# Token blocks of 512 columns with a last one of 384, in place of twelve of 502, in an attention and two-MLP kernel

## The chip, the cores and the metric

The kernel runs on one core of a Trainium2 chip. The metric is the device time of one execution in microseconds (us), taken as the median of several runs. The engines are TensorE (PE for its matrix passes, PEld for the loads of its stationary operand), VectorE (DVE), ScalarE (ACT), GpSimd (POOL) and SyncE (SP), whose queue issues all the DMAs here.

## The reference

6016 tokens of 256 channels. The first part is attention across channels, so its matrix of weights `a` is only 256 x 256; two MLPs of 2048 hidden units follow, with different activations.

```python
qn = q / (norm(q, axis=1) + 1e-06)          # norms over the 6016 tokens, per channel
kn = k / (norm(k, axis=1) + 1e-06)
s = kn.T @ qn / tau                         # 256 x 256
a = softmax(s)                              # over the last axis, +1e-9 in the denominator
x = v @ a                                   # 6016 x 256
h = x @ w_in;   x = (h * clip(h + 3, 0, 6) / 6) @ w_out      # 256 -> 2048 -> 256
h = x @ w2_in;  out = (relu(h) * relu(h)) @ w2_out           # 256 -> 2048 -> 256
```

## The kernel before

**Ahead of the main loop.** q and k come in 13 chunks; PE sums `k.T q` over 47 groups of 128 tokens (line 348) with plain fp32 matmuls, which the trace shows as two passes each. ACT and DVE build the sums of squares meanwhile. ACT makes the rounded copy `wi_hi` of w_in (line 458). Then comes the softmax on ACT and DVE, during which PE runs ten matmuls of 128 columns on a tile of ones (`keep_warm(WARM_SOFTMAX)`, line 330), then four transposes (line 360), then the product `aw = a @ w_in`, eight pieces of 512 columns with six passes each. So v is never multiplied by `a` itself: the first MLP's weights are `aw`.

**Three passes.** All products from there on are made in fp32r on operands that are split into a high and a low part: `three_passes` (lines 366 to 368) issues hi x hi, hi x lo and lo x hi, one matmul each, and every matmul is preceded by a load of its 128 x 128 stationary operand. "Pass" below means one such matmul.

**Main loop.** Tokens lie on the free axis, in NBLK = 12 blocks of TB = 502 columns (6024 columns for 6016 tokens). A block goes through two stages, A (first MLP) and C (second MLP), each of HT = 16 tiles of 128 hidden units. A tile needs `make` (six passes into PSUM bank H0 + f % 4), `relu` on ACT (line 508), `gate` on DVE (line 631 or 634), `high` on ACT (line 518), `low_part` on DVE (line 549), and `use` (six passes that add the tile's share to the output banks). PE runs `make` LAG = 4 tiles ahead of `use`. That gives 12 x 2 x 16 x 12 = 4608 passes, all 502 columns wide.

**Order.** The order is written out by hand. `tile_at` sets it: A of blocks 0 and 1, then a hardware loop (`Fori`) of TURNS = 10 turns, each C of block n and A of block n + 2, then C of blocks 10 and 11 written out. At some tiles ACT and DVE also do an extra (`extras`): split a block of v, split the output y1 of A for use by C, or copy the output y2 of C for its store. SP loads v and stores y2 in the same order. A's output has one pair of banks (Y1), so `use` of a block's first A tile waits until the block before is split (`y1_split`); between blocks 0 and 1 nothing lies in between.

**Memory.** The tiles u, g_hi, g_lo are four slots of TB x 4 = 2008 bytes each in a partition, and v_hi, y1_hi and their low parts two such slots, so slots after the first start at multiples of 2008 bytes. The pieces of `wi_hi` that the product `aw` streams are 2048 bytes long and start at multiples of 2048.

**End.** After the last pass ACT and DVE copy one half of the last output each (lines 535 and 659), and two DMAs store the halves.

Of the kernel before, what the change touches and what calls it, by code (L numbers as in the profile page):

```python
# [26 lines left out]
P = 128  # L27
# [3 lines left out]
ACT = mybir.ActivationFunctionType  # L31
AX_X = mybir.AxisListType.X

TB = 502
QK_CHUNKS = [2] + [4] * 10 + [3, 2]
SQ = 4
SUMS_AT = 44
WARM_START, WARM_SOFTMAX = 4, 10
LAG = 4
HB = 4  # L40
GB = 4
UB = 4
# [4 lines left out]
def attention_mlp_mlp(nc: bass.Bass, q: bass.AP, k: bass.AP, v: bass.AP, tau: bass.AP, w_in: bass.AP,  # L47
# [8 lines left out]
    NT = 2 * HT * NBLK  # L56
    PER = 2 * HT
    LOOP0 = PER
    TURNS = NBLK - 2
    TAIL0 = LOOP0 + PER * TURNS  # L60
    assert sum(QK_CHUNKS) == RG and CT == 2 and v.shape[0] == NBLK and NT - TAIL0 == PER
    assert PER % HB == 0 and PER % GB == 0 and PER % UB == 0


    def tile_at(t):
        if t < LOOP0:
            return "A", t // HT, t % HT
        if t < TAIL0:
            turn, p = divmod(t - LOOP0, PER)
            return ("C", turn, p) if p < HT else ("A", turn + 2, p - HT)  # L70
        p = t - TAIL0
        return "C", NBLK - 2 + p // HT, p % HT

    def at(n, i, per=PER):

# [2 lines left out]
    with ExitStack() as ctx:  # L78
# [52 lines left out]
        ident = sb("ident", [P, P], F32)  # L131
        tau_sb = sb("tau_sb", [P, 1], F32)
        rtau = sb("rtau", [P, 1], F32)
        norms = sb("norms", [P, C + CT], F32)
        kscale = sb("kscale", [P, CT], F32)
        s_sb = sb("s_sb", [P, CT, C], F32)
        top = sb("top", [P, CT], F32)
# [77 lines left out]
        def extras(f):  # L215
            if f < LOOP0:
                if 2 <= f < 2 + 2 * (NPIECE - WOUT_PIECES) and f % 2 == 0:
                    yield "w", WOUT_PIECES + (f - 2) // 2
                if f == 11:
                    yield "v", 1  # L220
                if f == HT + LAG - 1:
                    yield "y1", 0
            elif f < TAIL0:
                turn, p = divmod(f - LOOP0, PER)
                if p == 2:
                    yield "v", turn + 2
                if p == HT - 1:
                    yield "y1", turn + 1
                if p == HT + 5:
                    yield "y2", turn  # L230
            else:
                if f == TAIL0 + 5:
                    yield "y1", NBLK - 1
                if f == TAIL0 + HT + 5:
                    yield "y2", NBLK - 2

        def y1_parts(blk):
# [14 lines left out]
        def _(sp):  # L252
# [14 lines left out]
            def load_v(blk, i):  # L267
                sp.wait_ge(v_split, at(blk, i, 1))
                src = v[blk] if i is None else v[bass.ds(i + blk, 1)].rearrange("a p k n -> p (a k) n")
                sp.dma_start(v_raw[:, :, :], src).then_inc(v_in, 16)  # L270

            def store_y2(blk, i):
                sp.wait_ge(y2_copied, at(blk + 2, i, 1))
# [9 lines left out]
            with sp.Fori(0, TURNS) as i:  # L283
                load_v(2, i)
                store_y2(0, i)
            store_y2(NBLK - 2, None)
            sp.wait_ge(y2_copied, NBLK + 1)
            sp.dma_start(out[NBLK - 1, :, 0, :], v_raw[:, 0, :]).then_inc(last_out, 16)
            sp.wait_ge(last_half, 1)
            sp.dma_start(out[NBLK - 1, :, 1, :], v_raw[:, 1, :]).then_inc(last_out, 16)  # L290

            sp.wait_ge(y2_free, 16 * NBLK)
            sp.wait_ge(last_out, 32)
# [32 lines left out]
        def _(pe):  # L326
# [9 lines left out]
            for c, n in enumerate(QK_CHUNKS):  # L336
# [15 lines left out]
                    if r == WI_ROWS - 1:  # L352
                        last.then_inc(scores_past, 1)
                r0 += n
            keep_warm(WARM_SOFTMAX)

            for m in range(CT):
                pe.wait_ge(exp_done, m + 1)
# [22 lines left out]
            def make(f, i):  # L381

                kind, blk, ht = tile_at(f)
                if f >= HB:
                    pe.wait_ge(g_ready, at(f - HB + 1, i))
                if kind == "A" and ht == 0:
                    pe.wait_ge(v_split, at(blk + 1, i, 1))
                if f < HT and f % (512 // P) == 0:

                    pe.wait_ge(aw_split, 1 + max(n for n in range(NAW) if aw_piece(n)[0] == f * P))  # L390
                if f < HB:
                    pe.wait_ge(aw_split, (f - AW0) % 8 + 1)
# [5 lines left out]
                x_hi, x_lo = v_parts(blk) if kind == "A" else y1_parts(blk if i is None else 0)  # L398
                for kt in range(CT):
                    cols = slice(ht * P, (ht + 1) * P)  # L400
                    last = three_passes(ps[:, H0 + f % HB, 0:TB], hi[:, kt, cols], lo[:, kt, cols],
                                        x_hi[:, kt, :], x_lo[:, kt, :], kt == 0, kt == CT - 1)
                last.then_inc(h_ready, 1)

            def use(t, i):
# [8 lines left out]
                if kind == "C" and ht == 0 and t == TAIL0 + HT:  # L414
# [4 lines left out]
                bank = Y1 if kind == "A" else y2_bank(blk if i is None else 0)  # L419
                for m in range(CT):  # L420
                    cols = slice(m * P, (m + 1) * P)
                    last = three_passes(ps[:, bank + m, 0:TB], hi[:, ht, cols], lo[:, ht, cols],
                                        g_hi[:, t % GB, :], g_lo[:, t % GB, :], ht == 0, ht == HT - 1)
# [20 lines left out]
        def _(act):  # L444
# [25 lines left out]
            def extra(what, n, i):  # L470
# [2 lines left out]
                    nc.scalar.activation(piece(n)[1], stage(n), ACT.Copy).then_inc(w_hi_ready, 1)  # L473
                if what == "v":
                    act.wait_ge(v_in, at(16 * (n + 1), i, 16))
                    nc.scalar.activation(v_parts(n)[0][:, :, :], v_raw[:, :, :], ACT.Copy).then_inc(v_hi_ready, 1)
                if what == "y1":

                    act.wait_ge(g_used, at(HT if n == 0 else PER * n, i))
                    dst = y1_parts(n if i is None else 0)[0]  # L480
                    nc.scalar.activation(dst[:, :, :], ps[:, Y1:Y1 + CT, 0:TB], ACT.Copy,  # L481
                                         scale=1.0 / 6.0).then_inc(y1_hi_ready, 1)
                if what == "y2":
                    act.wait_ge(g_used, at(LOOP0 + HT + PER * n, i))
# [16 lines left out]

            def relu(f, i):

                kind, _, _ = tile_at(f)
                act.wait_ge(h_ready, at(f + 1, i))
                if f >= UB:
                    act.wait_ge(g_split, at(f - UB + 1, i))
                nc.scalar.activation(u[:, f % UB, :], ps[:, H0 + f % HB, 0:TB], ACT.Relu,  # L508
                                     bias=3.0 if kind == "A" else 0.0).then_inc(u_ready, 1)
                for what, n in extras(f):  # L510
                    extra(what, n, i)

            def high(t, i):

                act.wait_ge(g_ready, at(t + 1, i))
                if t >= GB:
                    act.wait_ge(g_used, at(t - GB + 1, i))
                nc.scalar.activation(g_hi[:, t % GB, :], u[:, t % UB, :], ACT.Copy).then_inc(g_hi_ready, 1)  # L518

            def step(t, i=None):  # L520
                if t + 1 < NT:
# [10 lines left out]
                step(t)  # L532

            act.wait_ge(first_half_done, 1)
            nc.scalar.activation(v_raw[:, 0, :], ps[:, Y1, 0:TB], ACT.Copy).then_inc(y2_copied, 1)


        @block.vector
        def _(dve):
# [58 lines left out]
            def extra(what, n, i):  # L598
# [4 lines left out]
                if what == "v":  # L603
                    dve.wait_ge(v_hi_ready, at(n + 1, i, 1))
                    hi, lo = v_parts(n)
                    low(lo[:, :, :], v_raw[:, :, :], hi[:, :, :]).then_inc(v_split, 1)
                if what == "y1":
                    dve.wait_ge(y1_hi_ready, at(n + 1, i, 1))
                    hi, lo = y1_parts(n if i is None else 0)
                    nc.vector.scalar_tensor_tensor(out=lo[:, :, :], in0=ps[:, Y1:Y1 + CT, 0:TB], scalar=1.0 / 6.0,  # L610
                                                   in1=hi[:, :, :].bitcast(F32), op0=ALU.mult,
                                                   op1=ALU.subtract).then_inc(y1_split, 1)

            extra("v", 0, None)
# [9 lines left out]

            def gate(f, i):

                kind, _, _ = tile_at(f)
                dve.wait_ge(u_ready, at(f + 1, i))
                h = ps[:, H0 + f % HB, 0:TB]
                if kind == "A":  # L630
                    ins = nc.vector.scalar_tensor_tensor(out=u[:, f % UB, :], in0=u[:, f % UB, :], scalar=6.0,  # L631
                                                         in1=h, op0=ALU.min, op1=ALU.mult)
                else:
                    ins = nc.vector.scalar_tensor_tensor(out=u[:, f % UB, :], in0=h, scalar=0.0,  # L634
                                                         in1=u[:, f % UB, :], op0=ALU.max, op1=ALU.mult)
# [4 lines left out]
            def low_part(t, i):  # L640
                dve.wait_ge(g_hi_ready, at(t + 1, i))
                low(g_lo[:, t % GB, :], u[:, t % UB, :], g_hi[:, t % GB, :]).then_inc(g_split, 1)

            def step(t, i=None):
                if t + 1 < NT:
# [10 lines left out]
                step(t)  # L656

            dve.wait_ge(g_used, NT)
            nc.vector.tensor_copy(v_raw[:, 1, :], ps[:, Y1 + 1, 0:TB]).then_inc(last_half, 1)  # L659


# [26 lines left out]
```

## Time and profile before

| | us |
|---|---|
| device time, median of 3 runs | 1127.64 (1125.78 to 1127.75) |
| profiled execution: span from first to last instruction | 1124.0 |
| PE busy | 1114.9 (99%) |
| DVE busy, ACT busy | 578.0 (51%), 505.7 (45%) |

The device time of the profiled execution itself is not given; its span lies 3.6 us below the median, and that is what lies around the span. A pass shows as about 0.39 us in a timeline because passes overlap; what one costs is the distance from its start to the next start.

### The profile page before, as it was taken

What the parts mean: (1) busy time and instruction counts of PE and PEld (TensorE: products, weight loads), DVE (VectorE), ACT (ScalarE), POOL (GpSimd) and SP (SyncE); (2) the same over time, 40 slices, a digit from 0 to 9 for tenths busy, and PEclk for the clock granted to TensorE, in tenths of its full rate; (3) what the DMA queues carried; (4) which work ended last, traced back from release to release, by engine and by line L of the source; (5) the groups of instructions that cost most, each with busy time, mean ns of one, the idle gap of its engine ahead of it and who ended that gap; (6) DMA issues with size and microseconds to landing.
All of it is one profiled execution on the core that took longest, in us unless ns stands there. A gap on an engine that the chain in (4) does not pass through costs nothing.

```text
span 1124.0 us, 13582 instructions
## 1 busy us (share of the span) xinstructions
PE 1114.9 (99%) x4882; PEld 921.3 (82%) x4882; DVE 578.0 (51%) x846; ACT 505.7 (45%) x865; POOL 0.8 (0%) x7
## 2 busy tenths in 40 slices
PE   8999999999999999999999999999999999999998
PEld 7888788888888888888888888888888888888887
DVE  6886445454454444544545445544445445454443
ACT  6675444444443444434444444444444444443443
POOL 0000000000000000000000000000000000000000
PEclk9999999999999999999999999999999999999999
DMA  9641000100100100100000010010010010000000
GB/s 359 249 150 38 1 1 1 37 0 0 37 0 0 37 0 0 37 0 0 13 23 0 0 37 0 0 37 0 0 37 0 0 37 0 0 18 1 0 19 19
DMA packets 13393, 33.28 MB, mean 30 GB/s; under 512 B 1216, under 2 KB 5568, under 8 KB 13376
## 3 DMA queue, kind: packets, MB, share of 16 engines
q1 hardware_dynamic: 13376, 33.05, 8.3%
q8 instruction: 11, 0.18, 0.1%
q14 instruction: 6, 0.05, 0.0%
HBM read 26.88 MB, written 6.17 MB: 29 GB/s over the span
## 4 chain that ended last, share of the span: by engine, by line
PE 98%; DVE 1%; DMA 1%; ACT 0%; SPq 0%; issue 0%
PE ps L368 32%; PE ps L366 32%; PE ps L367 32%; PE ps L348 3%; DMA k_sb<-in_k 1%; DVE norms L579 0%; DVE y_lo L610 0%; ACT y_hi L481 0%; DVE s_sb L584 0%; DVE top L587 0%; SPq L257 0%; DVE v_raw L659 0%; ACT s_sb L467 0%; DVE aT_lo L549 0%; PE ps L342 0%
## 5 line engine op out<-in xcount | busy, mean ns | idle before, releaser
L508 ACT ACTIVATE u<-ps 128x502 f32<-128x502 f32 x384 | 226.6, 590 | 589.1 <-PE ps L368 589.1
L634 DVE SCALAR_TENSOR_TENSOR u<-ps,u 128x502 f32<-128x502 f32 x192 | 130.7, 681 | 267.5 <-ACT u L508 267.4
L549 DVE TENSOR_TENSOR g_lo<-u,g_hi 128x502 fp32r<-128x502 f32 x384 | 258.8, 674 | 8.2 <-ACT g_hi L518 8.2
L631 DVE SCALAR_TENSOR_TENSOR u<-u,ps 128x502 f32<-128x502 f32 x192 | 130.1, 678 | 240.8 <-ACT u L508 240.0
L518 ACT ACTIVATE g_hi<-u 128x502 fp32r<-128x502 f32 x384 | 236.7, 616 | 0.3 <-PE ps L368 0.3
L368 PE MATMUL ps<-g_hi,w2o_lo 128*128 128x502 f32 x384 | 152.0, 396 | 0.0
L368 PE MATMUL ps<-g_hi,wo_lo 128*128 128x502 f32 x384 | 151.5, 394 | 0.0
L366 PE MATMUL ps<-g_hi,wo_hi 128*128 128x502 f32 x384 | 149.7, 390 | 1.0 <-DVE y_lo L610 1.0
L366 PE MATMUL ps<-v_hi,aw_hi 128*128 128x502 f32 x384 | 150.7, 392 | 0.0
L368 PE MATMUL ps<-v_hi,aw_lo 128*128 128x502 f32 x384 | 150.5, 392 | 0.0
L367 PE MATMUL ps<-g_lo,w2o_hi 128*128 128x502 f32 x384 | 150.4, 392 | 0.0
L367 PE MATMUL ps<-v_lo,aw_hi 128*128 128x502 f32 x384 | 150.3, 391 | 0.0
L366 PE MATMUL ps<-g_hi,w2o_hi 128*128 128x502 f32 x384 | 150.2, 391 | 0.0
L367 PE MATMUL ps<-g_lo,wo_hi 128*128 128x502 f32 x384 | 150.0, 391 | 0.0
L366 PE MATMUL ps<-y_hi,w2i_hi 128*128 128x502 f32 x352 | 138.0, 392 | 0.0
L368 PE MATMUL ps<-y_hi,w2i_lo 128*128 128x502 f32 x352 | 137.1, 389 | 0.0
L367 PE MATMUL ps<-y_lo,w2i_hi 128*128 128x502 f32 x352 | 137.0, 389 | 0.0
L367 PEld LDWEIGHTS ps<-v_lo,aw_hi 128*128 128x128 f32 x384 | 73.2, 191 | 15.6
L366 PEld LDWEIGHTS ps<-g_hi,wo_hi 128*128 128x128 f32 x384 | 72.4, 188 | 16.6 <-issue 1.5
L367 PEld LDWEIGHTS ps<-g_lo,w2o_hi 128*128 128x128 f32 x384 | 72.6, 189 | 16.1
L366 PEld LDWEIGHTS ps<-v_hi,aw_hi 128*128 128x128 f32 x384 | 72.8, 189 | 15.4
L367 PEld LDWEIGHTS ps<-g_lo,wo_hi 128*128 128x128 f32 x384 | 72.4, 189 | 15.8
(79 smaller groups left out, 845.4 us busy)
## 6 DMA issues: line engine op xcount, KB each, us to landing
v_raw<-in_v SPq DMA_DIRECT2D x12, 502.0 KB, 3.7
out_y<-y_sb SPq DMA_DIRECT2D x11, 502.0 KB, 3.3
q_sb<-in_q SPq DMA_DIRECT2D x10, 512.0 KB, 11.4
k_sb<-in_k SPq DMA_DIRECT2D x10, 512.0 KB, 12.5
w_raw<-in_w_out SPq DMA_DIRECT2D x8, 512.0 KB, 6.4
wi_raw<-in_w_in SPq DMA_DIRECT2D x4, 512.0 KB, 13.3
w_raw<-in_w_in SPq DMA_DIRECT2D x4, 512.0 KB, 4.3
q_sb<-in_q SPq DMA_DIRECT2D x2, 256.0 KB, 8.8
```

The costliest lines, as they stand in the source:

```text
L348: last = nc.tensor.matmul(ps[:, SC + m, 0:C], k_sb[:, r, m * P:(m + 1) * P], q_sb[:, r, :], start=(r == 0), stop=(r == RG - 1))
L366: nc.tensor.matmul(dst, w_hi, x_hi, start=first, stop=False)
L367: nc.tensor.matmul(dst, w_hi, x_lo, start=False, stop=False)
L368: return nc.tensor.matmul(dst, w_lo, x_hi, start=False, stop=final)
L508: nc.scalar.activation(u[:, f % UB, :], ps[:, H0 + f % HB, 0:TB], ACT.Relu, bias=3.0 if kind == "A" else 0.0).then_inc(u_ready, 1)
L518: nc.scalar.activation(g_hi[:, t % GB, :], u[:, t % UB, :], ACT.Copy).then_inc(g_hi_ready, 1)
L549: return nc.vector.tensor_tensor(out_, in_, hi.bitcast(F32), ALU.subtract)
L631: ins = nc.vector.scalar_tensor_tensor(out=u[:, f % UB, :], in0=u[:, f % UB, :], scalar=6.0, in1=h, op0=ALU.min, op1=ALU.mult)
L634: ins = nc.vector.scalar_tensor_tensor(out=u[:, f % UB, :], in0=h, scalar=0.0, in1=u[:, f % UB, :], op0=ALU.max, op1=ALU.mult)
```

## The change

TB becomes 512, so blocks 0 to 10 hold 512 tokens and block 11 the other 384 (`LAST`). All slots become 2048 bytes. `cols_of` gives a block's width, and every instruction on block 11 works on 384 columns. TURNS becomes 9, since the loop's last turn now holds A of the narrow block and is written out behind the loop; the order of tiles and extras stays. The matmuls during the softmax become twelve fp32r passes on `wi_hi`, behind a wait for its four copies. `norms` moves into the free end of the q and k area.

```diff
-TB = 502
+TB = 512
-WARM_START, WARM_SOFTMAX = 4, 10
+WARM_START = 4
+WARM_SOFTMAX = (512, 512, 512, 512, 384, 384, 384, 256, 256, 256, 128, 128)
-    TURNS = NBLK - 2
+    TURNS = NBLK - 3
+    LAST = NTOK - (NBLK - 1) * TB
-        p = t - TAIL0
-        return "C", NBLK - 2 + p // HT, p % HT
+        n, ht = divmod(t - TAIL0, HT)
+        return (("C", NBLK - 3), ("A", NBLK - 1), ("C", NBLK - 2), ("C", NBLK - 1))[n] + (ht,)
+    def cols_of(blk, i=None):
+        return LAST if i is None and blk == NBLK - 1 else TB
-        norms = sb("norms", [P, C + CT], F32)
+        norms = in_arena("norms", [P, C + CT], F32, 2 * RG * C * 4)
-            keep_warm(WARM_SOFTMAX)
+            pe.wait_ge(wi_hi_ready, NWI)
+            for n in WARM_SOFTMAX:
+                nc.tensor.matmul(ps[:, WARM, 0:n], wi_hi[:, 1, 0:P], wi_hi[:, 0, 0:n], start=True, stop=True)
...
+                w = cols_of(blk, i)
-                    last = three_passes(ps[:, H0 + f % HB, 0:TB], hi[:, kt, cols], lo[:, kt, cols],
-                                        x_hi[:, kt, :], x_lo[:, kt, :], kt == 0, kt == CT - 1)
+                    last = three_passes(ps[:, H0 + f % HB, 0:w], hi[:, kt, cols], lo[:, kt, cols],
+                                        x_hi[:, kt, 0:w], x_lo[:, kt, 0:w], kt == 0, kt == CT - 1)
...
-                nc.scalar.activation(u[:, f % UB, :], ps[:, H0 + f % HB, 0:TB], ACT.Relu,
+                nc.scalar.activation(u[:, f % UB, 0:w], ps[:, H0 + f % HB, 0:w], ACT.Relu,
...
-            nc.vector.tensor_copy(v_raw[:, 1, :], ps[:, Y1 + 1, 0:TB]).then_inc(last_half, 1)
+            nc.vector.tensor_copy(v_raw[:, 1, 0:LAST], ps[:, Y1 + 1, 0:LAST]).then_inc(last_half, 1)
```

On PE, between the scores and the product `aw` (ps is PSUM, wi_hi the rounded copy of w_in, aT_hi and aT_lo the transposed softmax), there stood before:

```order
L348 MATMUL ps<-q_sb,k_sb 128x256 x6
L330 MATMUL ps<-ones 128x128 x10
L360 MATMUL ps<-ident,s_sb 128x128 x4
L366 MATMUL ps<-wi_hi,aT_hi 128x512
L367 MATMUL ps<-wi_lo,aT_hi 128x512
L368 MATMUL ps<-wi_hi,aT_lo 128x512
```

and now:

```order
L363 MATMUL ps<-q_sb,k_sb 128x256 x6
L372 MATMUL ps<-wi_hi 128x512 x4
L372 MATMUL ps<-wi_hi 128x384 x3
L372 MATMUL ps<-wi_hi 128x256 x3
L372 MATMUL ps<-wi_hi 128x128 x2
L377 MATMUL ps<-ident,s_sb 128x128 x4
```

The ten fp32 matmuls on ones became twelve fp32r passes of falling width at the same place; nothing else moved.

On PE, where `make` goes over from block 10 to block 11 in stage C near the end (g is a tile of block 10 that `use` reads, v_hi and v_lo hold block 11's input to C), there stood before:

```order
L366 MATMUL ps<-g_hi,w2o_hi 128x502
L367 MATMUL ps<-g_lo,w2o_hi 128x502
L368 MATMUL ps<-g_hi,w2o_lo 128x502
L366 MATMUL ps<-v_hi,w2i_hi 128x502
L367 MATMUL ps<-v_lo,w2i_hi 128x502
L368 MATMUL ps<-v_hi,w2i_lo 128x502
```

and now:

```order
L383 MATMUL ps<-g_hi,w2o_hi 128x512
L384 MATMUL ps<-g_lo,w2o_hi 128x512
L385 MATMUL ps<-g_hi,w2o_lo 128x512
L383 MATMUL ps<-v_hi,w2i_hi 128x384
L384 MATMUL ps<-v_lo,w2i_hi 128x384
L385 MATMUL ps<-v_hi,w2i_lo 128x384
```

The passes are the same ones in the same order; only their widths changed. In all there are 11 x 384 = 4224 passes of 512 columns and 384 of 384 columns, 4608 as before.

## Rows read from the trace of the kernel before

**Rows 1.** The page: span, busy time by engine, granted clock, chain by engine.

```profile
span 1124.0 us, 13582 instructions
PE 1114.9 (99%) x4882; PEld 921.3 (82%) x4882; DVE 578.0 (51%) x846; ACT 505.7 (45%) x865; POOL 0.8 (0%) x7
...
PEclk9999999999999999999999999999999999999999
...
PE 98%; DVE 1%; DMA 1%; ACT 0%; SPq 0%; issue 0%
```

**Rows 2.** Windows, PE: stretch and length, busy (passes), clock, DMA share, GB/s.

```profile
53.20:63.27 10.07, 10.07 (x45) 1.00 0.33 108
...
300.00:400.00 100.00, 100.00 (x439) 1.00 0.03 11
```

**Rows 3.** Timeline of PE, 512-wide passes of `aw`: start, length, line, names, shape.

```profile
53.20 0.40 PE L366 MATMUL ps<-wi_hi,aT_hi 128*128 128x512 f32 x1
53.43 0.39 PE L367 MATMUL ps<-wi_lo,aT_hi 128*128 128x512 f32 x1
53.66 0.39 PE L368 MATMUL ps<-wi_hi,aT_lo 128*128 128x512 f32 x1
...
63.51 0.39 PE L366 MATMUL ps<-v_hi,aw_hi 128*128 128x502 f32 x1
```

**Rows 4.** Timeline where A of block 1 follows A of block 0.

```profile
113.94 0.39 PE L367 MATMUL ps<-v_lo,aw_hi 128*128 128x502 f32 x1
...
114.17 0.40 PE L368 MATMUL ps<-v_hi,aw_lo 128*128 128x502 f32 x1
...
115.61 0.46 PE L366 MATMUL ps<-g_hi,wo_hi 128*128 128x502 f32 x1 [1.05 <-DVE y_lo L610]
```

**Rows 5.** Timeline of the end.

```profile
1115.90 0.68 DVE L549 TENSOR_TENSOR g_lo<-u,g_hi 128x502 fp32r<-128x502 f32 x1 [0.17 <-ACT g_hi L518]
...
1116.57 0.39 PE L367 MATMUL ps<-g_lo,w2o_hi 128*128 128x502 f32 x1
...
1119.96 0.59 ACT L535 ACTIVATE v_raw<-ps 128x502 f32<-128x502 f32 x1 [4.10 <-PE ps L368]
...
1120.21 0.39 PE L368 MATMUL ps<-g_hi,w2o_lo 128*128 128x502 f32 x1
...
1120.64 0.68 DVE L659 COPY v_raw<-ps 128x502 f32<-128x502 f32 x1 [4.06 <-PE ps L368]
```

**Rows 6.** Timeline of the softmax.

```profile
48.79 2.39 PE L330 MATMUL ps<-ones 128*128 128x128 f32 x20
...
51.02 0.38 PE L360 MATMUL ps<-ident,s_sb 128*128 128x128 f32 x2
51.34 0.19 ACT L467 ACTIVATION_READ_ACCUMULATOR s_sb<-s_sb,top 128x1 f32 x1
...
51.86 0.43 DVE L549 TENSOR_TENSOR aT_lo<-ps,aT_hi 128x256 fp32r<-128x256 f32 x1 [0.96 <-ACT aT_hi L490]
...
52.43 0.47 PE L366 MATMUL ps<-wi_hi,aT_hi 128*128 128x512 f32 x1 [0.41 <-DVE aT_lo L549]
```

**Rows 7.** The copies of w_in, one line's instructions: ns min/median/max, first and last start.

```profile
L458 ACT ACTIVATE wi_hi<-wi_raw x4: 1040/1050/1059, 37.8 to 41.1; 128x1024 fp32r<-128x1024 f32 x4
```

**Rows 8.** Timeline of PEld, the first two fp32r loads.

```profile
52.40 0.19 PEld L366 LDWEIGHTS ps<-wi_hi,aT_hi 128*128 128x128 f32 x1 [0.62 <-issue]
52.51 0.19 PEld L367 LDWEIGHTS ps<-wi_lo,aT_hi 128*128 128x128 f32 x1
```

**Rows 9.** The chain that ended last, in order of time: start, length, what.

```profile
8.96 36.53 PE ps L348 x168
...
204.99 0.26 PE ps L368
215.97 0.26 PE ps L368
```

**Rows 10.** DMA issues of the outputs: count, KB each, us to landing.

```profile
out_y<-y_sb SPq DMA_DIRECT2D x11, 502.0 KB, 3.3
...
out_y<-v_raw SPq DMA_DIRECT2D x2, 251.0 KB, 2.1
```

More of the change, by code:

```diff
@@ L58, in attention_mlp_mlp @@
     LOOP0 = PER
-    TURNS = NBLK - 2
+    TURNS = NBLK - 3
+    LAST = NTOK - (NBLK - 1) * TB
     TAIL0 = LOOP0 + PER * TURNS
-    assert sum(QK_CHUNKS) == RG and CT == 2 and v.shape[0] == NBLK and NT - TAIL0 == PER
+    assert sum(QK_CHUNKS) == RG and CT == 2 and v.shape[0] == NBLK and NT - TAIL0 == 2 * PER and LAST % 2 == 0
     assert PER % HB == 0 and PER % GB == 0 and PER % UB == 0
@@ L231, in extras @@
             else:
-                if f == TAIL0 + 5:
+                if f == TAIL0 + 2:
+                    yield "v", NBLK - 1
+                if f == TAIL0 + HT - 1:
+                    yield "y1", NBLK - 2
+                if f == TAIL0 + HT + 5:
+                    yield "y2", NBLK - 3
+                if f == TAIL0 + 2 * HT + 5:
                     yield "y1", NBLK - 1
-                if f == TAIL0 + HT + 5:
+                if f == TAIL0 + 3 * HT + 5:
                     yield "y2", NBLK - 2
@@ L269, in load_v @@
                 src = v[blk] if i is None else v[bass.ds(i + blk, 1)].rearrange("a p k n -> p (a k) n")
-                sp.dma_start(v_raw[:, :, :], src).then_inc(v_in, 16)
+                w = cols_of(blk, i)
+                sp.dma_start(v_raw[:, :, 0:w], src[:, :, 0:w]).then_inc(v_in, 16)
             def store_y2(blk, i):
@@ L285, in _ @@
                 store_y2(0, i)
+            load_v(NBLK - 1, None)
+            store_y2(NBLK - 3, None)
             store_y2(NBLK - 2, None)
             sp.wait_ge(y2_copied, NBLK + 1)
-            sp.dma_start(out[NBLK - 1, :, 0, :], v_raw[:, 0, :]).then_inc(last_out, 16)
+            sp.dma_start(out[NBLK - 1, :, 0, 0:LAST], v_raw[:, 0, 0:LAST]).then_inc(last_out, 16)
             sp.wait_ge(last_half, 1)
-            sp.dma_start(out[NBLK - 1, :, 1, :], v_raw[:, 1, :]).then_inc(last_out, 16)
+            sp.dma_start(out[NBLK - 1, :, 1, 0:LAST], v_raw[:, 1, 0:LAST]).then_inc(last_out, 16)
             sp.wait_ge(y2_free, 16 * NBLK)
@@ L398, in make @@
                 x_hi, x_lo = v_parts(blk) if kind == "A" else y1_parts(blk if i is None else 0)
+                w = cols_of(blk, i)
                 for kt in range(CT):
                     cols = slice(ht * P, (ht + 1) * P)
-                    last = three_passes(ps[:, H0 + f % HB, 0:TB], hi[:, kt, cols], lo[:, kt, cols],
-                                        x_hi[:, kt, :], x_lo[:, kt, :], kt == 0, kt == CT - 1)
+                    last = three_passes(ps[:, H0 + f % HB, 0:w], hi[:, kt, cols], lo[:, kt, cols],
+                                        x_hi[:, kt, 0:w], x_lo[:, kt, 0:w], kt == 0, kt == CT - 1)
                 last.then_inc(h_ready, 1)
@@ L413, in use @@
                     pe.wait_ge(y1_split, at(blk, i, 1))
-                if kind == "C" and ht == 0 and t == TAIL0 + HT:
+                if kind == "C" and ht == 0 and t == TAIL0 + 3 * HT:
                     pe.wait_ge(y1_split, NBLK)
@@ L419, in use @@
                 bank = Y1 if kind == "A" else y2_bank(blk if i is None else 0)
+                w = cols_of(blk, i)
                 for m in range(CT):
                     cols = slice(m * P, (m + 1) * P)
-                    last = three_passes(ps[:, bank + m, 0:TB], hi[:, ht, cols], lo[:, ht, cols],
-                                        g_hi[:, t % GB, :], g_lo[:, t % GB, :], ht == 0, ht == HT - 1)
+                    last = three_passes(ps[:, bank + m, 0:w], hi[:, ht, cols], lo[:, ht, cols],
+                                        g_hi[:, t % GB, 0:w], g_lo[:, t % GB, 0:w], ht == 0, ht == HT - 1)
                     if t == NT - 1 and m == 0:
@@ L475, in extra @@
                     act.wait_ge(v_in, at(16 * (n + 1), i, 16))
-                    nc.scalar.activation(v_parts(n)[0][:, :, :], v_raw[:, :, :], ACT.Copy).then_inc(v_hi_ready, 1)
+                    w = cols_of(n, i)
+                    nc.scalar.activation(v_parts(n)[0][:, :, 0:w], v_raw[:, :, 0:w], ACT.Copy).then_inc(v_hi_ready, 1)
                 if what == "y1":
@@ L480, in extra @@
                     dst = y1_parts(n if i is None else 0)[0]
-                    nc.scalar.activation(dst[:, :, :], ps[:, Y1:Y1 + CT, 0:TB], ACT.Copy,
+                    w = cols_of(n, i)
+                    nc.scalar.activation(dst[:, :, 0:w], ps[:, Y1:Y1 + CT, 0:w], ACT.Copy,
                                          scale=1.0 / 6.0).then_inc(y1_hi_ready, 1)
@@ L502, in relu @@
             def relu(f, i):
-                kind, _, _ = tile_at(f)
+                kind, blk, _ = tile_at(f)
+                w = cols_of(blk, i)
                 act.wait_ge(h_ready, at(f + 1, i))
@@ L513, in high @@
             def high(t, i):
+                w = cols_of(tile_at(t)[1], i)
                 act.wait_ge(g_ready, at(t + 1, i))
@@ L517, in high @@
                     act.wait_ge(g_used, at(t - GB + 1, i))
-                nc.scalar.activation(g_hi[:, t % GB, :], u[:, t % UB, :], ACT.Copy).then_inc(g_hi_ready, 1)
+                nc.scalar.activation(g_hi[:, t % GB, 0:w], u[:, t % UB, 0:w], ACT.Copy).then_inc(g_hi_ready, 1)
             def step(t, i=None):
@@ L534, in _ @@
             act.wait_ge(first_half_done, 1)
-            nc.scalar.activation(v_raw[:, 0, :], ps[:, Y1, 0:TB], ACT.Copy).then_inc(y2_copied, 1)
+            nc.scalar.activation(v_raw[:, 0, 0:LAST], ps[:, Y1, 0:LAST], ACT.Copy).then_inc(y2_copied, 1)
         @block.vector
@@ L605, in extra @@
                     hi, lo = v_parts(n)
-                    low(lo[:, :, :], v_raw[:, :, :], hi[:, :, :]).then_inc(v_split, 1)
+                    w = cols_of(n, i)
+                    low(lo[:, :, 0:w], v_raw[:, :, 0:w], hi[:, :, 0:w]).then_inc(v_split, 1)
                 if what == "y1":
@@ L609, in extra @@
                     hi, lo = y1_parts(n if i is None else 0)
-                    nc.vector.scalar_tensor_tensor(out=lo[:, :, :], in0=ps[:, Y1:Y1 + CT, 0:TB], scalar=1.0 / 6.0,
-                                                   in1=hi[:, :, :].bitcast(F32), op0=ALU.mult,
+                    w = cols_of(n, i)
+                    nc.vector.scalar_tensor_tensor(out=lo[:, :, 0:w], in0=ps[:, Y1:Y1 + CT, 0:w], scalar=1.0 / 6.0,
+                                                   in1=hi[:, :, 0:w].bitcast(F32), op0=ALU.mult,
                                                    op1=ALU.subtract).then_inc(y1_split, 1)
@@ L625, in gate @@
             def gate(f, i):
-                kind, _, _ = tile_at(f)
+                kind, blk, _ = tile_at(f)
+                w = cols_of(blk, i)
                 dve.wait_ge(u_ready, at(f + 1, i))
-                h = ps[:, H0 + f % HB, 0:TB]
+                h, r = ps[:, H0 + f % HB, 0:w], u[:, f % UB, 0:w]
                 if kind == "A":
-                    ins = nc.vector.scalar_tensor_tensor(out=u[:, f % UB, :], in0=u[:, f % UB, :], scalar=6.0,
-                                                         in1=h, op0=ALU.min, op1=ALU.mult)
-                else:
-                    ins = nc.vector.scalar_tensor_tensor(out=u[:, f % UB, :], in0=h, scalar=0.0,
-                                                         in1=u[:, f % UB, :], op0=ALU.max, op1=ALU.mult)
+                    ins = nc.vector.scalar_tensor_tensor(out=r, in0=r, scalar=6.0, in1=h, op0=ALU.min, op1=ALU.mult)
+                else:
+                    ins = nc.vector.scalar_tensor_tensor(out=r, in0=h, scalar=0.0, in1=r, op0=ALU.max, op1=ALU.mult)
                 ins.then_inc(g_ready, 1)
@@ L640, in low_part @@
             def low_part(t, i):
+                w = cols_of(tile_at(t)[1], i)
                 dve.wait_ge(g_hi_ready, at(t + 1, i))
-                low(g_lo[:, t % GB, :], u[:, t % UB, :], g_hi[:, t % GB, :]).then_inc(g_split, 1)
+                low(g_lo[:, t % GB, 0:w], u[:, t % UB, 0:w], g_hi[:, t % GB, 0:w]).then_inc(g_split, 1)
             def step(t, i=None):
```

## The prediction

> **What bounds the kernel now.** I read the page first. PE is busy 99% of a span of 1124.0 us and makes 98% of the chain that ended last, while DVE and ACT are busy 51% and 45%; the granted clock is full, the level of 2.4 GHz, in all forty slices [rows 1]. So the time is the number of PE passes times what one costs, plus a short start and end. Next come the distances between starts in PE's timeline. The first 502-wide pass starts at 63.51 and the last at 1120.21 [rows 3, 5]: 4607 distances in 1056.70 us. One of them holds the only visible wait: from 114.17 to 115.61 PE waited for the split of block 0, 1.44 us where its neighbour took 0.23, so 1.21 us extra [rows 4]. The rest is 1055.49 / 4607 = **0.2291 us per 502-wide pass**. The window from 300 to 400 agrees roughly: 439 passes in 100 us, one or two of them cut by its edges [rows 2].
>
> At full clock 502 columns, one in each period of 2.4 GHz, would take 0.2092 us, so a pass costs 0.0199 us more than its columns. Other engines don't make this: DVE's last tile work starts at 1115.90 and takes 0.68, ACT's next work is at 1119.96, and from 1116.57 to 1120.21 PE goes through 16 distances in 3.64 us, 0.2275 each [rows 5].
>
> The view that decides the case is the product `aw` ahead of the loop. It is the same `three_passes` in fp32r, with a load ahead of each pass, but 512 wide and on operands that start at multiples of 2048 bytes. From 53.20 to 63.51 there are 45 such distances, 10.31 us or **0.2291 us per 512-wide pass** [rows 3], with DMA traffic at 108 GB/s beside it, where the loop has 11 [rows 2]. So in this trace a 512-wide pass on aligned slots costs what a 502-wide one costs on slots of 2008 bytes. The ten columns are free there.
>
> **The change part by part.**
>
> *4224 passes become 512 wide.* By the nearest rows, 0.2291 against 0.2291: no change. The bounds: the three passes of a group differ (0.23 each in the timeline to two digits [rows 3]; the widest mean I would accept from that spread is 0.0015 to either side), which is 4224 x 0.0015 = 6.3 us to either side. I take 0, since the `aw` passes are of the same kind, slot and width as the new ones. The far end, 0.0042 us more each, is a rival below.
>
> *384 passes become 384 wide.* The trace has no fp32r pass of that width. Bounded from two sides: in proportion to columns, 0.2291 x 384/512 = 0.1718; or only the 128 columns' own time falls away, 0.2291 - 128/2400 = 0.1758. I take the middle, 0.1738, because nothing tells the two apart. The saving is 384 x (0.2291 - 0.1738) = **21.2 us**, with 20.5 and 22.0 as ends. The whole gain therefore comes from the last block, which carries 118 columns fewer, while the other eleven carry 10 more each at no cost.
>
> Could a narrow pass be held up by its own load? The second fp32r load starts 0.11 us after the first [rows 8], below 0.17, so loads can follow one another faster than narrow passes would. Would ACT or DVE be late? A narrow step of 12 passes is 2.09 us. For 502 columns the two DVE operations take 0.68 each by the rows of that width [rows 5], 1.36 together and less at 384, and ACT is busy less than DVE [rows 1]. In the wide blocks a step stays near 2.75 us and both engines' work grows by 2%. They have cover; without it their excess over a step would be paid 16 times per stage.
>
> *Warm-up in the softmax.* Ten fp32 matmuls are 20 passes from 48.79 to 51.02, 2.23 us [rows 6]. The new ones take 4 x 0.229 + 3 x 0.172 = 1.43 us, and the five smaller ones between their columns at full clock, 0.43 us, and the width-independent worst, say 0.217 each as the 256-wide fp32 passes take (36.53 us for 168 [rows 9]), 1.09: 1.86 to 2.52 us in all. The wait ahead of them costs nothing: the last copy of w_in starts at 41.1 and takes 1.06 [rows 7]. Behind them on PE stand the transposes. If they are early, ACT's second exponential ends only at 51.53 [rows 6] and the split and the first `aw` pass at 52.43 stay: no gain. If they are 0.29 us late, the chain through ACT and DVE slips by at most that. I take 0 and keep 0 to +0.3. The clock has nothing to win here, as it is already full through the softmax and behind it [rows 1, 2].
>
> *The order and the wait between A of blocks 0 and 1.* Nothing is reordered; the loop's last turn is only written out. The 1.21 us wait follows two copies that grow 2%, about 0.04 us. `norms` moves to another address: 0. Loads of v and stores of y2 grow 2% and lie wholly beside PE.
>
> *The end.* DVE's last copy takes 0.68 us for 502 columns, and a split of 256 columns takes 0.43 [rows 5, 6], so 384 columns take about 0.56: -0.12. The last store falls from 251 to 192 KB. 502 KB land in 3.3 us and 251 in 2.1 [rows 10], which gives 0.0048 us per KB: -0.28.
>
> Sum: 0 - 21.2 + 0 + 0.04 - 0.4 = **-21.6 us**. The span goes from 1124.0 to 1102.4. The profiled execution's own device time is not given, so I set the 3.6 us between its span and the median as unchanged: 1127.6 - 21.6 = **1106.0 us**.
>
> **The rivals.**
>
> *Columns cost full price.* Here the extra 0.0199 us is a fixed part of each loop pass, and the `aw` passes are quicker for a reason of their own. Then a 512-wide pass takes 0.2333 and a 384-wide one 0.1799: 4224 x 0.0042 = +17.7, 384 x -0.0492 = -18.9, and the end -0.4. The time is 1126.0, no change that counts; only eight columns of padding are saved. For it: the spread from pass to pass is larger than the 0.0042 at stake. Against it: 45 aligned passes in a row, beside denser work on the other engines, average the same as the loop.
> The Trainium skill, page "TensorE: Matmul & The Clock Gate", section "Wait — 56ns, not 53.3ns?", states a rule of this shape: warm back-to-back matmuls start N / 2.4 + about 2.5 ns apart. That would be 211.7 ns for 502 columns, 215.8 for 512 and 162.5 for 384, and a change of -1.3 us over the 4608 passes. The trace disagrees with its level (229.1 ns for 502 and for 512 alike), so I give the shape a small chance.
>
> *Narrow passes are no cheaper.* If something other than columns sets the pace at 0.229 (which 502 and 512 being equal would also fit), only the end gains: 1127.2. Against it: 20 fp32 passes of 128 columns, each with its load, ran 0.11 apart [rows 6].
>
> *Slower: the long passes multiply.* The chain shows 72 single pieces of 0.26 us between loop passes, at places that repeat from turn to turn [rows 9]; by all distances of the timeline there are 144 in the 4608. Each costs about 0.026 above the mean. With every slot at the same offset, what causes them could strike one pass in four in place of one in thirty-two: 4224 x 0.25 x 0.026 = +27.5 us, so 1133.5. It decides from a share of 21.6 / (4224 x 0.026) = 20%. Against it: none of the 45 aligned distances is as long.
>
> That the change doesn't do what it says is ruled out by the listing of PE's instructions, where the widths stand.
>
> **How the numbers follow.** The forecast, with the wide pass within 0.0015 of 0.2291, has 0.71 and its own range is 1099 to 1113. A wide pass somewhat dearer, up to 0.2325 (1113 to 1120), has 0.07; a wide pass cheaper than 0.2276 has 0.04, half of it above 1097. Full-price columns have 0.10, narrow passes no cheaper 0.03, and multiplied long passes 0.05. The range from 1097 to 1120 holds 0.71 + 0.07 + 0.02 = 0.80. About 0.2%, 2.3 us, is what a measurement of this kernel can tell from no change. Faster by more: 0.71 + 0.07 + 0.04 = 0.82; within: 0.10 + 0.03 = 0.13; slower: 0.05.
>
> **What would show it.** Right: in the middle of the loop starts stay 0.229 apart; in C of block 11 they are 0.172 to 0.176 apart; the last pass starts near 1098.9; the transposes and the first `aw` pass stay at about 51.0 and 52.4; the wait between A of blocks 0 and 1 stays near 1.2. The prediction is wrong if the loop's distance is 0.233 (columns at full price), if the narrow ones stay at 0.229, or if pieces of 0.26 fill the chain.

## The result

The changed kernel takes 1095.62 us (median of 4 runs, 1093.79 to 1096.83) against 1126.88 before (1125.78 to 1127.75). The ratio is 0.9723 with an interval of 0.971 to 0.9735: 31 us faster, where 21.6 were forecast. The direction held. The time lies just below the stated range, and one term of the sum was far off.

The page of the changed kernel, its head, answers to [rows 1]:

```profile
span 1095.0 us, 13452 instructions
...
PE 1085.6 (99%) x4874; PEld 911.0 (83%) x4874; DVE 575.7 (53%) x846; ACT 505.0 (46%) x865; POOL 0.8 (0%) x7
```

PE is still busy 99% of the span, and nothing else has become the bound. So the change is in what a pass costs. The next rows are PE's timeline of the changed kernel (start, length, line, names, shape): in the loop, in the last block, and the first pass of the loop.

```profile
65.94 0.40 PE L383 MATMUL ps<-v_hi,aw_hi 128*128 128x512 f32 x1
...
300.11 0.39 PE L384 MATMUL ps<-g_lo,wo_hi 128*128 128x512 f32 x1
300.33 0.39 PE L385 MATMUL ps<-g_hi,wo_lo 128*128 128x512 f32 x1
300.56 0.39 PE L383 MATMUL ps<-g_hi,wo_hi 128*128 128x512 f32 x1
300.79 0.39 PE L384 MATMUL ps<-g_lo,wo_hi 128*128 128x512 f32 x1
...
1086.61 0.33 PE L383 MATMUL ps<-g_hi,w2o_hi 128*128 128x384 f32 x1
...
1091.64 0.34 PE L385 MATMUL ps<-g_hi,w2o_lo 128*128 128x384 f32 x1
```

From 1086.61 to 1091.64 lie 29 distances of narrow passes, 0.1734 us each; over all 383 of them the timeline gives 0.1736. For the wide ones a window from 200 to 900 us counts best. Its columns are length, busy time (passes), granted clock, DMA share and GB/s. A recorded pass is 0.39 us long and counts if it touches the window, so one pass costs 700.39 / count. First the kernel before, then the changed one:

```profile
200.00:900.00 700.00, 700.00 (x3057) 1.00 0.04 12
```

```profile
200.00:900.00 700.00, 700.00 (x3090) 1.00 0.03 12
```

That is 229.1 ns per 502-wide pass before and **226.7 ns per 512-wide pass** now. Passes with ten more columns became cheaper. In this window single distances are 226 or 227 ns now, and averaged by slot and by kind of pass they agree to 0.1 ns; before, they spread from 220 to 256 ns. The long pieces of [rows 9] are gone from the loop.

The sum over the loop: before, first to last pass 63.51 to 1120.21 [rows 3, 5], 1056.70 us; now 65.94 to 1091.64, 1025.70. That is -31.0, and it is nearly the whole gain. The end gives -0.4 as forecast (DVE's last copy 0.56). The start of this profiled execution is 2.4 us later, and that isn't the change: PE waited 2.20 us for k ahead of the pass at 9.53 where it had waited 1.77 ahead of the pass at 8.96, and then ran some passes at a lower clock. The windows from 9 to 13 us, before and after:

```profile
9.00:13.00 4.00, 4.00 (x19) 1.00 1.03 417
```

```profile
9.00:13.00 4.00, 3.47 (x9) 0.61 1.02 413
```

A granted clock of 0.61 is a mix of the two levels, 1.2 and 2.4 GHz. Two other runs of the same kernel, with a mean granted clock of 1.00 in place of 0.998, had spans of 1092.0 and 1092.7 us, and the kernel before has runs of both sorts.

### The profile page after: what moved, and what is told of

The parts are those of the page before. It is cut to its first block, busy times and chain, and to the rows that moved or that the text cites. A ratio compares the mean times of both kernels' runs of the same rounds, so it can differ in the third digit from the quotient of the medians.

```text
span 1095.0 us, 13452 instructions
## 1 busy us (share of the span) xinstructions
PE 1085.6 (99%) x4874; PEld 911.0 (83%) x4874; DVE 575.7 (53%) x846; ACT 505.0 (46%) x865; POOL 0.8 (0%) x7
## 4 chain that ended last, share of the span: by engine, by line
PE 98%; DMA 1%; DVE 1%; ACT 0%; SPq 0%; issue 0%
PE ps L383 32%; PE ps L385 32%; PE ps L384 31%; PE ps L363 3%; DMA k_sb<-in_k 1%; DVE norms L602 0%; DVE y_lo L635 0%; ACT y_hi L502 0%; DVE s_sb L607 0%; DVE top L610 0%; SPq L269 0%; ACT s_sb L486 0%; DVE v_raw L684 0%; DVE aT_lo L572 0%; PE ps L357 0%
## 5 line engine op out<-in xcount | busy, mean ns | idle before, releaser
L530 ACT ACTIVATE u<-ps 128x512 f32<-128x512 f32 (+1 forms) x384 | 226.3, 589 | 559.8 <-PE ps L385 559.8
L572 DVE TENSOR_TENSOR g_lo<-u,g_hi 128x512 fp32r<-128x512 f32 (+1 forms) x384 | 258.1, 672 | 8.4 <-ACT g_hi L541 8.2
L541 ACT ACTIVATE g_hi<-u 128x512 fp32r<-128x512 f32 (+1 forms) x384 | 236.1, 615 | 0.2 <-DVE u L659 0.2
L383 PE MATMUL ps<-g_hi,wo_hi 128*128 128x512 f32 (+1 forms) x384 | 147.7, 385 | 1.1 <-DVE y_lo L635 1.1
L385 PE MATMUL ps<-g_hi,w2o_lo 128*128 128x512 f32 (+1 forms) x384 | 147.8, 385 | 0.0
L384 PE MATMUL ps<-g_lo,w2o_hi 128*128 128x512 f32 (+1 forms) x384 | 147.7, 385 | 0.0
L384 PE MATMUL ps<-v_lo,aw_hi 128*128 128x512 f32 (+1 forms) x384 | 147.6, 384 | 0.0
L384 PE MATMUL ps<-g_lo,wo_hi 128*128 128x512 f32 (+1 forms) x384 | 147.6, 384 | 0.0
L383 PE MATMUL ps<-v_hi,aw_hi 128*128 128x512 f32 (+1 forms) x384 | 147.6, 384 | 0.0
L385 PE MATMUL ps<-v_hi,aw_lo 128*128 128x512 f32 (+1 forms) x384 | 147.6, 384 | 0.0
```

The source lines that it names most:

```text
L383: nc.tensor.matmul(dst, w_hi, x_hi, start=first, stop=False)
L384: nc.tensor.matmul(dst, w_hi, x_lo, start=False, stop=False)
L385: return nc.tensor.matmul(dst, w_lo, x_hi, start=False, stop=final)
L530: nc.scalar.activation(u[:, f % UB, 0:w], ps[:, H0 + f % HB, 0:w], ACT.Relu, bias=3.0 if kind == "A" else 0.0).then_inc(u_ready, 1)
L541: nc.scalar.activation(g_hi[:, t % GB, 0:w], u[:, t % UB, 0:w], ACT.Copy).then_inc(g_hi_ready, 1)
L572: return nc.vector.tensor_tensor(out_, in_, hi.bitcast(F32), ALU.subtract)
```

## The experiments

Where a ratio is given, the time is the median of four executions; elsewhere it is that of one. Executions of one kernel differ by up to 3 us here (1093.79 to 1096.83 for the changed kernel), while the distances in the loop repeat to 0.1 ns: six kernels with the same offsets modulo 256, the changed one among them, count 3090 passes each in the window from 200 to 900 us. "Distance" is always from the start of one pass to the next.

**Which part brings the gain: width or slots?** The first theory (S) said that the slots' starts matter, the rival (W) that the width does. One run puts 502 columns on the new slots (its tokens are laid out 502 to a slot of 512):

```diff
+BW = 502
...
-    LAST = NTOK - (NBLK - 1) * TB
+    LAST = BW
...
-        return LAST if i is None and blk == NBLK - 1 else TB
+        return BW
```

> The changed kernel, but with all twelve blocks 502 columns wide again, on its slots of 2048 bytes. Theory S (what a pass pays beyond its columns depends on where its operands start; slots of 2048 bytes pay 0.0135 us, as 226.8 - 512/2.4 and 173.6 - 384/2.4 both give, slots of 2008 bytes 0.020): a 502-wide pass costs 209.2 + 13.5 = 222.7 ns, 4608 of them 1026 us, and the time is that of the changed kernel within 3 us, 1094 to 1099. Theory W (the width is what matters: ten columns are free, and a narrow last block brings the rest): a 502-wide pass costs 227 to 229 ns on any slot, and the time is 1118 to 1127.

It took 1100.77 us, ratio 0.9769 (0.9752 to 0.9785), so the slots alone bring 25 of the 31 us. Its window has

```profile
200.00:900.00 700.00, 700.00 (x3136) 1.00 0.04 13
```

which is 223.3 ns per pass, 5.8 less than the same width on slots of 2008 bytes. S had asked for 222.7 and W for 227 or more. The width adds the rest, 5 us: 3072 columns fewer are 1.3 of them, and the 502-wide passes aren't even (220, 222.5, 222.5 and 228.3 ns in turn), which costs most of the others: 223.3 is 0.8 ns above its columns and the 13.3 ns that the even 512-wide passes pay beyond theirs, 3.7 us over 4608 passes.

The other run keeps the slots and widens the last block:

```diff
-    LAST = NTOK - (NBLK - 1) * TB
+    LAST = TB
```

> The changed kernel with the last block at 512 columns too, 128 of them padding. Theory S: 384 passes go from 173.6 to 226.8 ns, so +20.4 us against the changed kernel, 1116, which is still 11 us below the kernel before although it computes 120 columns more. Theory W gives the same sum here from the measured passes; a result at 1127 or above would say that the narrow block is the whole gain.

1115.16 us, ratio 0.9898 (0.9882 to 0.9915). Computing 6144 columns in place of 6024 is still 11 us faster than before. The narrow block itself is worth 19.5 us.

**Only g's slots moved.** Three runs change the stride of g_hi's and g_lo's slots, GS = 514, 528 and 516 columns. GBYTES, where g_lo begins, is 8256 with 514 and 516 and 8448 with 528, so in the first and the last g_lo's first slot moves too, by 64 bytes:

```diff
-        GBYTES = -(-GB * TB * 4 // 32) * 32
+        GS = 514
+        GBYTES = 8256
...
-        g_hi = in_tiles("g_hi", [P, GB, TB], F32R, 0)
-        g_lo = in_tiles("g_lo", [P, GB, TB], F32R, GBYTES)
+        g_hi = in_tiles("g_hi", [P, GB, GS], F32R, 0)
+        g_lo = in_tiles("g_lo", [P, GB, GS], F32R, GBYTES)
```

> The changed kernel with the four slots of g_hi and of g_lo 2056 bytes apart, so that they start 0, 8, 16 and 24 bytes past a multiple of 64; nothing else moves by anything but a multiple of 64 except what lies behind them. Theory S: the passes of use that stream g cost more in slots 1 to 3 (up to 7 ns each, so up to 2304 x 0.75 x 0.007 = 12 us in all), those of make stay at 226.8. Theory W: every pass stays at 226.8.

> The changed kernel with the slots of g_hi and g_lo 2112 bytes apart: they start 0, 64, 128 and 192 bytes past one another, all on multiples of 64. Theory A (the absolute start matters, and multiples of 64 are free): every pass stays at 226.7 ns and the time at 1096 within 2. Theory R (the offset between the operand that streams and the weights that are loaded beside it matters; in the changed kernel all start at 128 past a multiple of 512): the passes of use in slots 1 to 3 change by some ns, and with the carry to the next passes seen in the run with 2056 bytes the mean goes to about 230, time 1108 to 1114.

> The changed kernel with the slots of g_hi and g_lo 2064 bytes apart, so that they start 0, 16, 32 and 48 bytes past a multiple of 64. If 16 bytes are the unit, passes stay at 226.7 ns and the time at 1096; if 64 are, the mean is near the 231.4 of the run with 2056 bytes and the time near 1114; if 32 are, slot 0 and 2 are clean and about half of that remains, 1104 to 1106.

Their windows, in the order 2056, 2112, 2064 bytes:

```profile
200.00:900.00 700.00, 700.00 (x3027) 1.00 0.04 12
```

```profile
200.00:900.00 700.00, 700.00 (x3048) 1.00 0.04 12
```

```profile
200.00:900.00 700.00, 700.00 (x3044) 1.00 0.04 12
```

That is 231.4, 229.8 and 230.1 ns, and 1114.27, 1109.59 and 1111.86 us. So six or seven of eight slots moved by 8 to 192 bytes each, and 14 to 19 us of the gain were lost. S missed twice. First, multiples of 64 bytes aren't free, nor is 16 or 32 the unit: all three strides cost. Second, `make` doesn't read g, yet with 2056 bytes its passes rose from 226.7 to 230.4 ns (those of `use` to 232.4): passes with another start slow the passes behind them too. With 2112 bytes, where neither first slot moves, the passes of `use` on the first slots stay at 226.7 ns on average and those on the other slots take 231.9. That it isn't the absolute start was shown by moving everything:

```diff
+        sb("pad", [P, 8], F32)
         aw_hi = sb("aw_hi", [P, CT, F], F32R)
```

> The changed kernel with 32 bytes put ahead of the first tensor: every operand of the loop, weights and slots alike, starts 32 past a multiple of 64, and all offsets between them stay. Theory A with 64 as the unit: every pass pays, mean 229 to 233 ns, time 1106 to 1120. Theory R, or a unit of 32 or less: 226.7 ns and 1096.

1094.67 us and 3090 passes in the window, the same as the changed kernel. What counts is an offset between operands, as theory R in the expectations says; its forecasts for 2112 bytes (a mean of about 230 ns, 1108 to 1114 us) and for this run held.

**The product `aw`, the row that misled the forecast.** Each of its passes streams w_in's pieces while the transposed softmax, aT, is the stationary operand. Its timeline in the changed kernel shows passes that cost more than those of [rows 3]:

```profile
54.97 0.40 PE L384 MATMUL ps<-wi_lo,aT_hi 128*128 128x512 f32 x1
55.20 0.40 PE L385 MATMUL ps<-wi_hi,aT_lo 128*128 128x512 f32 x1
55.44 0.40 PE L383 MATMUL ps<-wi_hi,aT_hi 128*128 128x512 f32 x1
...
65.94 0.40 PE L383 MATMUL ps<-v_hi,aw_hi 128*128 128x512 f32 x1
```

From 55.20 to 65.94 there are 46 distances of 0.2335, against 0.2291 before. The change doesn't touch these passes. It moved aT, which lies behind the slots. By the allocation the stream starts 64 bytes (modulo 256) after aT's offset in the kernel before, and 96 bytes after it in the changed one. One run moves aT to the same offset as w_in:

```diff
+        sb("pad", [P, 88], F32)
         aT_hi = sb("aT_hi", [P, CT, CT, P], F32R)
```

> The changed kernel with 352 bytes ahead of the transposed softmax, so that aT_hi and aT_lo start at 128 past a multiple of 512 as all other operands do (before: 32 past a multiple of 64 in the changed kernel, on a multiple of 64 but 192 away from the streamed wi_hi in the kernel before). Theory A and R: the 48 passes of aw fall from 233 to 226.7 ns, 0.3 us in all. Theory A also says that the 229 ns of the kernel before, whose starts are all multiples of 64, has another reason. If the passes stay at 233, the weights' start doesn't matter.

```profile
53.01 0.39 PE L386 MATMUL ps<-wi_hi,aT_lo 128*128 128x512 f32 x1
53.23 0.39 PE L384 MATMUL ps<-wi_hi,aT_hi 128*128 128x512 f32 x1
53.46 0.39 PE L385 MATMUL ps<-wi_lo,aT_hi 128*128 128x512 f32 x1
53.69 0.39 PE L386 MATMUL ps<-wi_hi,aT_lo 128*128 128x512 f32 x1
```

Now they are 0.227 apart like the loop's. The kernel takes 1094.47 us, ratio 0.972 (0.9704 to 0.9736). It ties with the changed kernel, as 48 passes at 6.7 ns are only 0.3 us.

**A stream against its weights, or against the stream before it?** R1 and R2. Eight runs put 32 to 256 bytes between the weights' area and everything that the loop streams. The streams keep their offsets to one another. With 32 bytes:

```diff
+        sb("pad", [P, 8], F32)
         in_late = region("late", 5 * BLK)
```

> The changed kernel with 32 bytes between the weights' area and the slots: all that the loop streams (v, y1, g) starts 32 bytes further on, the weights stay, so streams keep their offsets among each other and change them against the weights by 32. Theory R1 (a stream against the weights loaded beside it): passes rise from 226.7 to 228 to 233 ns, time 1100 to 1121. Theory R2 (a stream against the stream before it): 226.7 ns and 1096.

> The same with 64 bytes. R1: 228 to 233 ns, time 1100 to 1121; if it stays at 226.7 while 32 doesn't, 64 is the unit for weights against streams. R2: 226.7 ns and 1096.

> The same with 192 bytes, the offset (with the other sign) that the product aw had between weights and streams in the kernel before, where its passes took 231.5, 226 and 229 ns, mean 228.9. R1: about that mean in the whole loop, 4224 x 2.2 ns = +9 us, 1103 to 1108. R2: 226.7 ns and 1096.

> The same with 256 bytes. R1: some offset may also be cheaper than none; 256 is as far as two starts can be apart if only the place within 512 bytes counts, so below 226.7 ns would show here or nowhere, and otherwise 228 to 233 ns. R2: 226.7 ns and 1096.

The windows of 32, 64 and 256 bytes:

```profile
200.00:900.00 700.00, 700.00 (x3002) 1.00 0.04 12
```

```profile
200.00:900.00 700.00, 700.00 (x3060) 1.00 0.04 12
```

```profile
200.00:900.00 700.00, 700.00 (x3090) 1.00 0.03 12
```

R2 is dead: with 32 bytes the time is 1125.26 us, nearly all of the gain is gone, and no instruction, width or slot has changed. R1 holds, but two of its numbers fell: 32 bytes cost more than I had allowed, and 192 gave 233.4 ns, not 228.9. The sign counts, and `aw` in the kernel before was the case of 64, not of 192: the run with 64 bytes shows its very row in the loop, 228.9 ns in steps of 229, 232 and 226. Uneven steps aren't a reliable sign, though: with 192 bytes every distance in the window is 233 or 234 ns, as even as at 0 and 6.7 ns dearer. 256 bytes are as good as none. Four more runs filled the gaps:

> The changed kernel with 96 bytes between weights' area and slots. The product aw has this offset in the changed kernel and takes 230, 232 and 238 ns there: 233 ns in the loop, time near 1124. If the offset alone didn't decide, 226.7 to 229.

> The same with 128 bytes. If the cost repeats every 128 bytes: 226.7 ns and 1096. It can't quite, as 64 and 192 differ (228.9 and 233.3); with a period of 256 the middle may be dearest, 233 or more, 1124 or more, or cheapest, below 226.7.

> The same with 160 bytes. Between 128 and 192: 229 to 235 ns, time 1106 to 1130. Below 226.7 ns would give a kernel faster than the changed one.

> The same with 224 bytes, 32 short of 256. If the cost is symmetric about zero, it is that of 32, 233.4 ns, 1124; if the stream may start a little ahead of the weights at no cost, 226.7 ns or less, 1096 or less.

All eight beside the changed kernel; the cost of a pass is 700.39 us over the window's count:

| stream's start after the weights', bytes modulo 256 | passes in the window | ns per 512-wide pass | us |
|---|---|---|---|
| 0 (changed kernel) | 3090 | 226.7 | 1095.62 |
| 32 | 3002 | 233.3 | 1125.26 |
| 64 | 3060 | 228.9 | 1105.79 |
| 96 | 3002 | 233.3 | 1123.40 |
| 128 | 3015 | 232.3 | 1119.20 |
| 160 | 2990 | 234.2 | 1125.81 |
| 192 | 3001 | 233.4 | 1123.59 |
| 224 | 3002 | 233.3 | 1122.47 |
| 256 | 3090 | 226.7 | 1096.24 |

For 512 columns zero is the cheapest of the multiples of 32, by 2 to 8 ns, and the cost isn't symmetric about it: 32 and 224 cost the same, but 64 and 192 differ by 4.4 ns. The run with 96 bytes shows the `aw` row of the changed kernel, 231, 232 and 237.5 ns. Starts between these multiples weren't tried for the streams as a whole.

**The table holds for 512 columns only.** The narrow passes of the same runs go another way. Here are two of them in the last block, 80 distances apart, with 224 bytes and then with 192:

```profile
1102.97 0.34 PE L384 MATMUL ps<-v_hi,w2i_hi 128*128 128x384 f32 x1
...
1116.83 0.34 PE L386 MATMUL ps<-g_hi,w2o_lo 128*128 128x384 f32 x1
```

```profile
1103.78 0.34 PE L384 MATMUL ps<-v_hi,w2i_hi 128*128 128x384 f32 x1
...
1117.91 0.34 PE L386 MATMUL ps<-g_hi,w2o_lo 128*128 128x384 f32 x1
```

That is 173.3 and 176.6 ns. Over the last 150 distances of each run a narrow pass takes 173.3 ns at 0, 64, 160 and 224 bytes, 176.7 at 32, 96 and 192, and 176.0 at 128. So 160, the dearest offset for 512 columns, costs a 384-wide pass no more than 0 does: the price depends on offset and width together.

**A common start takes some passes to set in.** The changed kernel's first loop passes, behind those of `aw` at 96 bytes, are 236, 228, 233 and 230 ns apart, and then 227, 227 and 226. In the run with aT moved, the wait for `y1_split` ends with a distance of 306, and the next nine are 229, 234, 236, 224, 231, 235, 229, 232 and 231 before 226.7 is back, though no operand has another start there. The four 512-wide warm-up passes stream wi_hi against weights from wi_hi, at a common start, and are 229, 233 and 236 apart in the changed kernel: they end before the cheap steps begin. The passes of `make` that g's slots slowed fit that.

**The warm-up.** One run goes back to the ten fp32 matmuls:

```diff
-            pe.wait_ge(wi_hi_ready, NWI)
-            for n in WARM_SOFTMAX:
-                nc.tensor.matmul(ps[:, WARM, 0:n], wi_hi[:, 1, 0:P], wi_hi[:, 0, 0:n], start=True, stop=True)
+            keep_warm(WARM_SOFTMAX)
```

> The changed kernel with the old ten fp32 matmuls on ones during the softmax. Both theories: the warm-up is off the path, the first pass of the product aw starts within 0.3 us of the same distance from the last score pass, and the loop's passes stay at 226.8 ns; the time stays within 2 us of the changed kernel's.

1096.64 us, no difference. In the changed kernel the last score passes begin at 48.38, the transposes at 53.03 and `aw` at 54.66:

```profile
48.38 2.84 PE L363 MATMUL ps<-q_sb,k_sb 128*128 128x256 f32 x12
...
53.03 0.40 PE L377 MATMUL ps<-ident,s_sb 128*128 128x128 f32 x2
...
54.66 0.47 PE L383 MATMUL ps<-wi_hi,aT_hi 128*128 128x512 f32 x1 [0.38 <-DVE aT_lo L572]
```

With the old warm-up the same three:

```profile
48.14 2.84 PE L363 MATMUL ps<-q_sb,k_sb 128*128 128x256 f32 x12
...
53.05 0.38 PE L375 MATMUL ps<-ident,s_sb 128*128 128x128 f32 x2
...
54.45 0.47 PE L381 MATMUL ps<-wi_hi,aT_hi 128*128 128x512 f32 x1 [0.41 <-DVE aT_lo L570]
```

The transposes come 4.65 us after the score passes in place of 4.91, and `aw` 6.28 in place of 6.31: PE is ready a quarter of a microsecond earlier and waits for ACT and DVE instead.

## Why the prediction was right in sign and wrong in size

**The step that failed is the term "4224 passes become 512 wide: 0".** It measured 226.8 ns on average over the whole loop against 229.1, -2.3 ns each, -9.8 us; the bound was 6.3 to either side. I had taken the `aw` passes of [rows 3] as the nearest row, because they agree with the new passes in kind, width and slot. They agree in all but one thing that I didn't look at: where the weights lie against the stream. They were the case of 64 bytes, and the single steps of 229, 232 and 226 ns behind their mean were rounded to 0.23 in the rows. The equality of 0.2291 and 0.2291, on which "the ten columns are free" rested, was a coincidence. One number is a mean over the many offsets that slots of 2008 bytes bring with them (2008 is 216 modulo 256, while all weights start at multiples of 512 from one another). The other is the cost of one offset. The prediction gave a wide pass cheaper than 0.2276 a chance of 0.04, half of it for times below the range, and that is what came.

**The narrow passes came out right by luck.** 0.1736 was measured for 0.1738, the middle between two ends. Of the two, the one by which 128 columns fall away at their own time was right, but it started from 0.2291 in place of 0.2267; that error and the choice of the middle cancel. The prediction also put the whole gain down to the narrow block, but the run with twelve blocks of 512 gains 11 us without one. Taken apart by the other run, the same 31.0 us of the loop read: offsets give about 5.8 ns on each of 4608 passes (26.7 us, 502 columns on the new slots), and the change of widths, with 3072 columns fewer and even steps, gives the rest. Columns do cost full price at offset zero: 226.7 - 173.6 = 53.1 ns for 128 columns, and 128 / 2.4 GHz is 53.3. At the other offsets the same difference is 56 to 61. The Trainium skill's rule (page "TensorE: Matmul & The Clock Gate", section "Wait — 56ns, not 53.3ns?") has this slope, and at offset zero the trace agrees; its fixed part of about 2.5 ns doesn't hold for these fp32r passes, which 512 wide pay 13.3 ns at the best offset measured and 16 to 21 at the others.

**The rival "columns cost full price" was right about the columns and wrong about the outcome.** Its number for a 512-wide pass, 233.3 ns, is what the runs show at offsets of 32, 96, 192 and 224 bytes, and its time of 1126 us is nearly that of the runs with 32 and 160. Had the slots fallen 32 bytes further on, the forecast would have lost to it. It overlooked, as I did, that the extra 0.0199 us isn't a constant.

**The rival of multiplied long passes** had the wrong sign: the long pieces vanished with the uneven offsets. That narrow passes are no cheaper was refuted by the narrow rows.

**The rest held.** The warm-up, 0: shown by a run. The wait between A of blocks 0 and 1: 1.50 us from start to start, 1.27 beyond a pass, where 1.25 was expected. ACT and DVE stayed under cover: busy 46% and 53%, and the narrow steps show no wait of PE. The end: -0.4. The 3.6 us between span and median, set as unchanged, are not what lies around a span, as I had written: that is 1.8 (1096.76 against 1095.0), and the rest is the distance of that one execution from the median. It moves nothing in the forecast.

What isn't settled is the mechanism. The weights of the next pass are loaded while a pass streams (in the changed kernel the load for the pass at 300.11 starts at 299.88, together with the pass before it), so a stream meets two sets of weights, its own and the next; as all weights of the loop share one offset, the runs can't tell which of them counts. Nor do they say why the width changes which offsets are dear, or why passes at a common start run dearer at first.

## What to carry to other kernels

Where passes of matmuls bound a kernel, look at the start addresses as well as at the widths: let the streamed operands and the stationary ones start at the same place modulo 256 bytes, with slots whose stride is a multiple of that, and pad to get there. That was the cheapest for the fp32r passes of 512 columns and among the cheapest for those of 384; other types and shapes weren't tried, so measure the steady distance there. Uneven distances between passes of equal shape in PE's timeline are a hint, but even ones prove nothing (192 bytes), and uneven ones came at a common start too (502 columns). A row of another stretch is a price only if its addresses agree too, so when two different causes give the same mean, ask for one measurement that varies just one of them.

## What the runs showed of the hardware

- A 512-wide fp32r pass with its own load of 128 x 128 weights costs 226.7 ns when stream and weights start at the same place modulo 256 bytes, and 228.9 to 234.2 at the other seven multiples of 32. Padding alone, 32 bytes, moved this kernel from 1095.6 to 1125.3 us.
- Where the common start lies made no difference: 32 bytes ahead of everything left 226.7 ns.
- For 384 columns the dear offsets are others: 173.3 ns at 0, 64, 160 and 224 bytes, 176.0 to 176.7 at the remaining ones.
- Behind a wait or passes at another offset, up to nine passes at a common start take 224 to 236 ns before 226.7 sets in.
- Mixed offsets spread: with g's slots moved, passes that stream other operands rose from 226.7 to as much as 230.4 ns on average.
- At the start, a wait of 2.20 us for data was followed by a window at a granted clock of 0.61, where one of 1.77 us was followed by 1.00; the execution's first loop pass came 2.4 us later.
